# Three expert tiles beside the last batch's routing, and half-array matmuls for the last rows of the spatial product

### What is the reference?

```python
# attention, B=4 H=8 S=1152
q_pool = q.reshape(B, H, S // 2, 2, D).mean(axis=3)
attn = softmax(scale * q_pool @ k.T); x = attn @ v        # -> (4, 576, 512)
# gated MLP
h = np.maximum(x @ w_in, 0.0)                            # 1024 columns
u, v = h[..., :512], h[..., 512:]
v_n = (v - mu) / np.sqrt(var + 1e-06)
v_s = np.einsum('ts,bsd->btd', w_spatial, v_n) + b_spatial[None, :, None]
x = (u * v_s) @ w_out
# routed experts
for b in range(B):
    prev_e = -1
    for s in range(S):
        fresh_e = int(np.argmax(logits[b, s]))
        e = fresh_e if s == 0 or local_gate[b, s] < 0.5 or prev_e < 0 else prev_e
        prev_e = e
        p = softmax(logits[b, s])
        out[b, s] = p[e] * (np.maximum(x[b, s] @ w1[e], 0.0) @ w2[e])
```

### Which lines change?

Two things are changed.

1. After two batches VectorE picks the expert with most tokens so far. Its w1 and w2 are loaded and split in the mixer's last batch, in the place of expert 0's, and it takes the first place in the table. Three row tiles of it (the rows that three batches have scattered) are worked on from the end of the last projection. Pieces of the last batch's routing are put between the pieces of tile 0 on TensorE (spread, placed, counts) and VectorE (choose, rank, tiles, tag, counts). The table has a new column OFFSET: how many of these three tiles were full. The later tiles of that expert start behind them; a tile that was not full is done again. PSUM banks and a few SBUF buffers are shared between mixer and experts.
2. The last 64 rows of each batch's x are loaded twice, to partitions 0 to 63 and 64 to 127, and the last 64 rows of the spatial weights likewise. The last row tile of the spatial product then uses partitions 0 to 63 for the first 288 tokens and 64 to 127 for the second 288, in turn.

```diff
+ENTRIES = 5
+EARLY = 3
 def load_x(b):
     for t in range(QT):
         rows = rows_of(t)
-        sp.dma_start(x_in[0:rows, t], xd[b, t * P:t * P + rows]).then_inc(x_loaded[t], 16)
+        for at in range(0, P, rows):
+            sp.dma_start(x_in[at:at + rows, t], xd[b, t * P:t * P + rows]).then_inc(x_loaded[t], 16)
...
+        sp.wait_ge(s["early_ready"], 1)
+        chosen_expert = sp.value_load(early[0:1, 0:1], min_val=0, max_val=E - 1)
         sp.dma_start(stage[:].rearrange("p (k n) -> p k n", k=KD),
-                     w1.rearrange("e (k p) n -> e p k n", p=P)[0]).then_inc(s["w1_loaded0"], 16)
+                     w1.rearrange("e (k p) n -> e p k n", p=P)[chosen_expert]).then_inc(s["w1_loaded0"], 16)
...
-        def halves(out, terms):
+        def halves(out, cols):
             for half in range(2):
-                cols = slice(half * HT, (half + 1) * HT)
-                mm = three(out[:, half, 0:HT], [(a, (bh[:, cols], bl[:, cols])) for a, (bh, bl) in terms])
+                tokens = slice(half * HT, (half + 1) * HT)
+                i = 0
+                for t in range(QT - 1):
+                    for v, w in ((val_h, wsp_h), (val_h, wsp_l), (val_l, wsp_h)):
+                        nc.tensor.matmul(out[:, half, 0:HT], v[:, t, cols], w[:, t, tokens],
+                                         start=(i == 0), stop=False)
+                        i += 1
+            for i, (v, w) in enumerate(((val_h, wsp_h), (val_h, wsp_l), (val_l, wsp_h))):
+                for half in range(2):
+                    rows = slice(half * REM, (half + 1) * REM)
+                    tokens = slice(half * HT, (half + 1) * HT)
+                    mm = nc.tensor.matmul(out[:, half, 0:HT], v[rows, QT - 1, cols], w[rows, QT - 1, tokens],
+                                          start=False, stop=(i == 2))
...
-        def project(b):
+        def project(b, more):
...
+                if t == 1 and not more:
+                    pe.wait_ge(s["held_ready"], 1)
+                    nc.tensor.matmul(held_row, const("ones", E)[:, 0:E], held[:], start=True, stop=True
+                                     ).then_inc(s["held_spread"], 1)
...
             for t in range(2, QT):
+                if t == QT - 1:
+                    turn_first()
...
+    def tensor_last(pe, piece):
+        if piece == "spread":
+            spread(pe, B - 1)
+        elif piece == "placed":
+            placed(pe, B - 1)
...
+    def pick_early(dve, part):
...
+        then(nc.vector.tensor_reduce(most[:], held_row, AX.X, ALU.max))
+        then(nc.vector.scalar_tensor_tensor(out=ranked[:], in0=held_row, scalar=most[:], in1=desc,
+                                            op0=ALU.is_ge, op1=ALU.mult))
+        then(nc.vector.tensor_reduce(pick[:], ranked[:], AX.X, ALU.max))
+        then(nc.vector.tensor_scalar(pick_id[:], pick[0:1], -1.0, float(E), ALU.mult, ALU.add))
+        nc.vector.tensor_copy(early[:], pick_id[:]).then_inc(s["early_ready"], 1)
...
+    def early_offset(dve):
...
+        then(nc.vector.tensor_scalar(full_below[:], carry[:], float(1 - P), None, ALU.add))
+        then(nc.vector.tensor_scalar(full[:], const("tiles", E)[:, 0:EARLY], full_below[:], None, ALU.is_lt))
+        then(nc.vector.tensor_reduce(full_tiles[:], full[:], AX.X, ALU.add))
+        then(nc.vector.tensor_tensor(entries[:, OFFSET:OFFSET + 1], full_tiles[:], picked[:], ALU.mult))
...
 # experts, SyncE
+        for g in range(EARLY):
+            load_rows(g, chosen_expert * CAP + (g * P + 1), B - 1)
         sp.wait_ge(s["counts_ready"], 1)
         places(sp, place)
...
 # experts, TensorE
+        def tile(e, par, g, last):
+
+            pe.wait_ge(s["xt_lo"], g + 1)
+            first(par, 0, range(3 * KD)).then_inc(s["first_done"], 1)
+            if last:
+                tensor_last(pe, "spread")
+            first(par, 1, range(4))
+            turn_h(g, 0)
+            pe.wait_ge(s["result_ready"], 2 * g + 1)
+            first(par, 1, range(4, 9))
+            pe.wait_ge(s["w2_lo"], PIECES * e + PIECES)
+            first(par, 1, range(9, 3 * KD)).then_inc(s["first_done"], 1)
+            pe.wait_ge(s["ht_lo"], 2 * g + 1)
+            second(par, range(2))
+            turn_h(g, 1)
+            second(par, range(2, 4))
+            if last:
+                tensor_last(pe, "placed")
+                pe.wait_ge(s["ht_lo"], 2 * g + 2)
+                second(par, range(4, 6))
+                tensor_last(pe, "counts")
+                turn_x(pe, g + 1)
+                second(par, range(6, K2)).then_inc(s["second_done"], 1)
+            else:
+                turn_x(pe, g + 1)
+                pe.wait_ge(s["ht_lo"], 2 * g + 2)
+                second(par, range(4, K2)).then_inc(s["second_done"], 1)
...
+        pe.wait_ge(s["w1_lo"], PIECES)
+        tile(0, 0, 0, True)
+        with pe.Fori(1, EARLY) as g:
+            tile(0, 0, g, False)
         places(pe, place)
...
 # experts, VectorE
+        def between():
+            h_low(0, 0)
+            relu_b(0)
+
+        vector_last(dve, "choose")
+        vector_last(dve, "rank", between)
+        vector_last(dve, "tiles")
+        h_low(0, 1)
+        vector_last(dve, "tag")
+        vector_last(dve, "counts")
+        x_low(dve, 1)
+        finish(0)
+        with dve.Fori(1, EARLY) as g:
+            h_low(g, 0)
+            relu_b(g)
+            h_low(g, 1)
+            x_low(dve, g + 1)
+            finish(g)
         places(dve, place)
```

More of the change, by code:

```diff
@@ L40 @@
 LIST = E + 2
-TILES, BEFORE, EXPERT, IN_USE = range(4)
+TILES, BEFORE, EXPERT, IN_USE, OFFSET = range(5)
+ENTRIES = 5
+EARLY = 3
+FRONT = 16
 CAP = TOKENS + P
@@ L831, in mixer_and_routing @@
     over = sb("over", [E, TOKENS // P])
-    entries = sb("entries", [E, 4])
+    entries = sb("entries", [E, ENTRIES])
+    held = sb("held", [E, E])
+    most = sb("most", [E, 1])
+    ranked = sb("ranked", [E, E])
+    pick = sb("pick", [E, 1])
+    is_pick = sb("is_pick", [E, E])
+    order_row = sb("order_row", [E, E])
+    down = sb("down", [E, 1])
+    picked = sb("picked", [E, 1])
+    order_own = sb("order_own", [E, 1])
+    precedes = sb("precedes", [E, E])
+    pick_id = sb("pick_id", [1, 1])
+    full_below = sb("full_below", [E, 1])
+    full = sb("full", [E, EARLY])
+    full_tiles = sb("full_tiles", [E, 1])
+    left = sb("left", [E, 1])
     ahead = sb("ahead", [E, 2])
     at_place = sb("at_place", [E, LIST])
-    smalls = pb("smalls", [P, 2, 512])
+    smalls, wide, tall = banks
     small = [smalls[:, i] for i in range(2)]
     codes = smalls[0:E, :, 0:HT]
-    wide = [pb(f"wide{i}", [P, 2, 512]) for i in range(2)]
-    tall = [pb(f"tall{i}", [P, 512]) for i in range(2)]
+    held_row = wide[0][0:E, 0, 0:E]
     router_out = tall[0][:, 0:KD * 16].rearrange("p (m c) -> p m c", m=KD)[:, :, 0:E + 4]
@@ L927, in pool_program, with pool_last, spread, placed @@
             pool.sem_inc(s["y_free"], 1)
-        scatter(B - 1)
-    def tensor_program(pe):
+    def pool_last(pool):
+        for t in range(QT):
+            rows = rows_of(t)
+            if t == 0:
+                pool.wait_ge(s["y_tagged"], 3 * (B - 1) + 3 + 1)
+                pool.sem_inc(s["scatter_go"], 1)
+            pool.indirect_dma_start(
+                out=sorted_dram,
+                out_offset=bass.IndirectOffsetOnAxis(ap=slot[0:rows, t:t + 1], axis=0),
+                in_=y_last[0:rows, t, 0:ROW], in_offset=None).then_inc(s["scattered"], 16)
+    def spread(pe, b):
+        pe.wait_ge(s["code_ready"], b + 1)
+        for t in range(QT):
+            for half in range(2):
+                a, e = max(t * P, half * HT), min(t * P + rows_of(t), (half + 1) * HT)
+                if a < e:
+                    mm = nc.tensor.matmul(codes[:, half, a - half * HT:e - half * HT], code8[:, t],
+                                          ident[:, a - t * P:e - t * P], start=True, stop=True)
+        mm.then_inc(s["spread_done"], 1)
+    def placed(pe, b):
+        pe.wait_ge(s["scan_step"], RANK * (b + 1))
+        for t in range(QT):
+            mm = nc.tensor.matmul(small[0][:, 16 * t:16 * t + E + 1], place[:, t * P:(t + 1) * P],
+                                  const("pick", E), start=True, stop=True)
+        mm.then_inc(s["placed_done"], 1)
+    def tensor_program(pe, turn_first):
         def turn_x(b, t):
@@ L1010, in spatial @@
                 cols = slice(m * P, (m + 1) * P)
-                halves(wide[m % 2], [
-                    ((val_h[:, t, cols], val_l[:, t, cols]), (wsp_h[:, t], wsp_l[:, t]))
-                    for t in range(QT)]).then_inc(s["sp_done"], 1)
+                halves(wide[m % 2], cols).then_inc(s["sp_done"], 1)
         def y_part(t, ks):
@@ L1060, in router_weights @@
             mm.then_inc(s["wlogit_done"], 1)
[L1062 to L1081, removed]
         first_x(0)
@@ L1120, in tensor_program, with scalar_program @@
         project_last(B - 1)
[L1121 to L1136, removed]
+    def tensor_last(pe, piece):
```

(165 more changed lines are left out.)

354 lines of the change are left out of this document (166 added, 188 removed).

### What does the profiler show before the change?

One profiled execution on the slowest core, in us unless ns is written; L12 is line 12 of the kernel. 1 busy time (PEld: TensorE's weight loads), 2 busy tenths in 40 slices (PEclk: granted clock), 3 DMA queues, 4 the chain that ended last, 5 costly groups with the idle time before them and its releaser, 6 DMA issues.

```text
span 1193.0 us, 23668 instructions
## 1 busy us (share of the span) xinstructions
PE 1107.6 (93%) x7289; PEld 1021.8 (86%) x7290; DVE 703.8 (59%) x1322; ACT 596.1 (50%) x1165; POOL 575.5 (48%) x734
## 2 busy tenths in 40 slices
PE   7999999999999999999788999999848999799997
PEld 6999999999999999999578898989736787677785
DVE  5787878778887877877433262635623532543522
ACT  5777777777777777776141332324303411522311
POOL 5888888888888888887010001010224400450400
PEclk9999999999999999999869999999958999899999
DMA  5445544345554434433500104020246512531110
GB/s 205 130 148 157 157 137 131 103 113 155 148 157 144 135 111 111 140 108 99 169 12 1 41 1 150 0 75 10 67 164 212 173 37 68 199 109 42 35 44 23
DMA packets 68109, 125.92 MB, mean 106 GB/s; under 512 B 8238, under 2 KB 19630, under 8 KB 68080
## 3 DMA queue, kind: packets, MB, share of 16 engines
q1 hardware_dynamic: 38720, 53.01, 14.6%
q10 hardware_dynamic: 23376, 52.59, 14.4%
q0 software_dynamic: 5984, 19.95, 4.9%
HBM read 69.25 MB, written 57.33 MB: 106 GB/s over the span
## 4 chain that ended last, share of the span: by engine, by line
PE 40%; DVE 4%; DMA 3%; ACT 2%; issue 2%; POOL 0%; DVEq 0%; ACTq 0%; SPq 0%; POOLq 0%
PE second_ps L1648 10%; PE first_ps L1640 8%; PE wide L951 7%; PE tall L951 5%; PE tall L1020 3%; PE smalls L1020 2%; PE ht_ps L1632 1%; DMA w_raw<-moe_w 1%; DMA rows_in<-sorted_tokens 1%; PE xt_ps L1625 1%; DVE spatial_l L1306 1%; DVE val L1302 1%; ACT spatial_h L1170 1%; PE tall L1058 1%; DVE w_l L1777 1%
## 5 line engine op out<-in xcount | busy, mean ns | idle before, releaser
L679 DVE TENSOR_SCALAR_CACHE_REDUCE probs<-scores 128x1152 f32<-128x1152 f32 x144 | 195.5, 1357 | 86.5 <-PE scores L497 86.4
L497 PE MATMUL scores<-k_t,q_t 128*128 128x384 f32 x960 | 198.6, 345 | 2.2 <-DVE q_t L692 0.8
L646 ACT CAST pt_h<-ring 128x384 fp32r<-128x384 f32 x288 | 138.7, 482 | 95.9 <-PE ring L504 93.6
L504 PE MATMUL ring<-consts,probs 128*128 128x128 f32 x1296 | 181.0, 273 | 1.1 <-DVE pt_l L743 1.1
L607 ACT ACTIVATE probs<-probs,neg_max 128x1152 f32<-128x1152 f32 x144 | 181.0, 1257 | 0.4 <-DVE probs L679 0.3
L522 PE MATMUL acc<-pt_h,v_parts 128*128 128x256 f32 (+1 forms) x576 | 170.8, 318 | 7.3 <-POOL pt_l L352 6.8
L497 PEld LDWEIGHTS scores<-k_t,q_t 128*128 128x128 f32 x960 | 164.5, 191 | 3.6 <-DVE probs L679 1.4
L522 PE MATMUL acc<-pt_l,v_parts 128*128 128x256 f32 (+1 forms) x576 | 157.2, 295 | 0.0
L504 PEld LDWEIGHTS ring<-consts,probs 128*128 128x128 f32 x1296 | 151.8, 142 | 3.7 <-DVE pt_l L743 2.5
L352 POOL TENSOR_TENSOR pt_l<-mid,pt_h 128x384 fp32r<-128x384 f32 x144 | 145.4, 1009 | 11.8
L743 DVE TENSOR_TENSOR pt_l<-ring,pt_h 128x384 fp32r<-128x384 f32 x288 | 145.7, 547 | 0.0
(11 more groups left out here) (229 smaller groups left out, 2500.1 us busy)
## 6 DMA issues: line engine op xcount, KB each, us to landing
sorted_tokens<-pad_row ACTq DMA_DIRECT2D x16, 2570.0 KB, 11.6
x_and_u<-moe_w POOLq DMA_DIRECT2D x10, 1024.0 KB, 6.1
k_nat<-k SPq DMA_DIRECT2D x32, 288.0 KB, 2.8
v_nat<-v SPq DMA_DIRECT2D x32, 288.0 KB, 4.5
q_nat<-q SPq DMA_DIRECT2D x32, 256.0 KB, 3.0
w_raw<-moe_w ACTq DMA_DIRECT2D x3, 2048.0 KB, 11.3
rows_in<-sorted_tokens SPq DMA_DIRECT2D x23, 257.0 KB, 2.7
x_heads<-x_pair SPq DMA_DIRECT2D x16, 256.0 KB, 2.1
```

The source lines that it names most:

```text
L497: mm = nc.tensor.matmul(scores[:, c, 0:CK], q_t[:, side, n + par], k_t[par][:, c * CK:(c + 1) * CK], start=(i == 0), stop=(i == len(terms) ...
L504: mm = nc.tensor.transpose(ring[c][:, i * P:(i + 1) * P], probs[n % 3][:, c, i * P:(i + 1) * P], ident)
L646: nc.scalar.copy(pt_h[:, 3 * c:3 * c + 3, n * P:(n + 1) * P], ring[c][:, 0:CK].rearrange("p (i r) -> p i r", i=3)).then_inc(s["high_done"], 1)
L679: nc.vector.tensor_scalar(probs[n % 3][:], scores[:, :, 0:CK], -0.5 * DH ** -0.5, None, ALU.mult, ALU.min, accum_out=neg_max[:, n % 3:n % ...
```

### What were the times without the change?

| | us |
|---|---|
| median of three runs | 1193.81 |
| lowest, highest | 1193.77, 1196.24 |
| the profiled execution's own time | 1194.69 |
| its span | 1193.0 |
| TensorE matmuls busy | 1107.6 (93%) |
| VectorE busy | 703.8 (59%) |
| ScalarE busy | 596.1 (50%) |
| GpSimd busy | 575.5 (48%) |

### What happened to the run time?

New time over old: 0.976, so faster.

The changed kernel took 1163.73 us (median of four runs, 1163.05 to 1164.26), against 1193.79 for the kernel before (1190.02 to 1196.24): a ratio of 0.976 with a 95% interval of 0.9739 to 0.9781, 30 us less. Measured again on another chip, it took 1166.14 us (1164.19 to 1168.49) against 1192.53, a ratio of 0.9768 (0.9755 to 0.9782), 26 us less. The forecast was 1159 us with a range of 1151 to 1170.

What follows compares the result with a forecast made beforehand. TensorE was taken to bound the expert stage, except in the serial chain after the last projection, where it has almost nothing to do. Sum: 1193.8 - 32.4 - 4 + 2 = 1159.4 us; predicted 1159, range 1151 to 1170.

Steps and rivals of the forecast that it cites:

- The rival that the weight stall in tile 0 was the main cost: Expert stage, kernel before: splitting the second expert's weights behind tile 0 gives 9 us or more, 1185 or less; no chance given.
- The term for the early tiles, 32.4 us: Start of the expert stage: the activation copy in tile 3 comes at 912.8 instead of 945.24 us, 32.4 us less.
- The question whether tiles would be done twice: Chosen expert: about 7 tiles, so three full after three batches; total stays 22. Otherwise three tiles done twice cost 37 us.
- The half-array matmuls, 4 us: Spatial product: 3 of 30 matmuls go for each of 16 products, 6.2 us; 4 counted, as pairs may not overlap fully.
- The 2 us set aside for the clock and for waits: Tile 0 of the expert stage: 2 us added for a lower clock or waits inside it.

### Why was the prediction right, and which terms were off?

**The main cause.** The expert stage no longer starts behind a serial chain. Before, TensorE had 5.11 us of matmuls in the 25.9 us between the last projection and the first expert tile, and tile 0 then took 23.6 us at a clock of 0.72. Now tile 0, with the whole routing between its pieces, takes 18.7 us at a clock of 1.00, and tiles 1 and 2 follow at 12.3 and 12.8 us. From the end of the projection to the last tile the traces show 26 to 28 us less, of the 26 to 30 us that the medians show. The terms can be read from the traces: the chain itself gives 25.9 us, less the 6.4 by which the routing makes tile 0 longer than a plain tile (18.7 against 12.3). The low clock and the late start behind the chain give 2.4 and 1.1 us. That is 23 us. The other part of the long tile 0 before is a wait of 4.9 us behind ScalarE, which split the next expert's weights into their high and low parts and had waited for them, and 2.6 us of low clock after it; a part of these 7.5 us is paid back later.

**What each piece of the overlap hides.** With the routing put back in front of tile 0, and everything else as changed, the kernel took 1174.49 us: 9 us more by its trace, 10.5 by the ratios. With only one early tile instead of three it took 1181.72 us, 15.6 more than the changed kernel beside it (18 by the ratios); TensorE then waited 19.1 us for the rows of tile 1. So about a third of the gain is the routing chain inside tile 0, and most of the rest is the scatter, the row load and the weight load behind tiles 1 and 2. The two runs undo different pieces, and their costs together come to 25 to 28 us, close to the whole. No run undid both at once, so that they add up is not shown. Nor was the new order of the experts tried alone; both runs keep it, and their sum leaves it a few microseconds at most.

**The rival that the weight stall in tile 0 was the main cost falls.** At 7.5 us in the trace it is a quarter of the gain. With that split put behind the tile in the kernel before, the time fell by 2.5 us only (ratio 0.9979, 0.9962 to 0.9997), as the stall then moved into tile 1, which took 18.8 us. So this run is a weaker test than its name says, and the bound from the trace is what rules the rival out.

**The term for the early tiles, 32.4 us, was right where it was taken and too large for the end.** In every tile ScalarE copies the next tile's rows, which serves as a mark. The prediction compared this copy in tile 3 of both kernels, 86.8 us behind the projection before against an estimated 54.4 after. Measured: 53.7. It had 18.5 us for tile 0, without a working, and 18.7 was measured. It had 12.33 for a plain tile, and tiles 1 and 2 took 12.3 and 12.8; the stretch up to the copy in tile 3 took 10.0 instead of 11.2. But by that copy the kernel before had gone through two weight splits, in tiles 0 and 2, with the delays that they cause in their own tile and the next. The changed kernel had only begun its first, in tile 3, which cost 0.7 us there. A split makes the following copy late: 922.33 - 908.25 = 14.1 us where a plain tile has 12.3. The changed kernel pays in tiles 4 and 7 to 9, and 5 of the 33 us are given back. The comparison should have been made where the same work lies behind both, at the last tile: 27.7 us (25.8 in the second profile of the changed kernel).

**The question whether tiles would be done twice was answered rightly from the trace.** The order of weight splits gave about seven tiles for the largest expert, and the chosen one did have seven; there are 22 tiles in both kernels.

**The half-array matmuls, 4 us, were sized wrongly.** The prediction counted that three of 30 matmuls per product hide, 6.2 us, and kept 4 for poor overlap. The overlap is nearly as good as it can be: with both halves on the same 64 rows a batch takes 64.93 us instead of 63.43, and 1.56 is the most that twelve hidden matmuls can give. But going from matmuls over 128 rows to pairs over 64 and back adds about 0.1 us at each of four steps, 0.4 us per product, and three hidden matmuls give back 3 x 0.13 = 0.4: a batch takes 63.43 us against 63.55 before. With this part undone the whole kernel took 1168.32 us (ratio 0.9787) against 1166.14 (0.9768): 2 us at best guess, with neither 0 nor 4 ruled out, and only 0.6 us of it seen in the batches. By the Trainium skill ("TensorE: Matmul & The Clock Gate", Part 3: Packing small matmuls) matmuls on different row groups run at the same time and a pack costs about one matmul plus 4 ns per further tile. The starts of the pairs agree with it, but the steps of 0.22 to 0.24 us at entry and exit are not in that model, and here they decide.

**The 2 us set aside for the clock and for waits were needed, though hardly for that.** The granted clock was 1.00 in tile 0 (0.91 in the second profile, where the copy in tile 0 came 0.9 us later behind the projection). They paid for something else too: the last projection itself got longer, 854.56 - 839.95 = 14.6 us from the last gate copy against 858.49 - 845.13 = 13.4 (14.0 in the second profile), since the first rows are transposed inside it (0.66 us of TensorE) and their load was waited for (0.4 us).

**How near it was.** The two terms that were off, by 5 to 7 us and by 2 to 4, both promised too much. The forecast of 1159 us was 4.7 and 7.1 us below the two measured medians, and it was the width of the range that took this in.

### What carries over to other kernels?

A serial chain of small steps between two stages costs its full length and also the clock of what follows it: a tile behind 13 us of routing took 14.7 us at a clock of 0.83 instead of 12.3 at 1.00. Work of the next stage whose input is already certain can be brought forward between the chain's steps, and one needs enough of it to cover the whole chain up to the last transfer: one tile, of 18.7 us with the routing in it, left 19 us of waiting here, three left none. When a gain is read at a mark in two traces, the mark has to have the same work behind it in both. And matmuls saved by using two halves of the array at once have to be more than the three per product here, which only paid for going into the form and out of it; that a longer run of pairs would pay was not tried.

### What did the runs show that was not expected?

- The last scatter and the first row load took 2.63 and 2.72 us with nothing large beside them. With one early tile they took 8.72 and 5.74 us, with 4 MB of weight loads on the way: 2 MB issued 2.4 us before the scatter and two loads of 1 MB just behind it. The kernel before had held the weights back until the first rows were there. By the Trainium skill ("DMA: Bandwidth & Descriptors", Queues, rings and completion order) each DMA engine goes round its queues packet by packet; that small transfers got two to three times longer beside large ones agrees with it. In the changed kernel the same crowding occurs: the DMA share is 0.98 beside tile 1, the five scatters took 8.8 us at the median (3.5 before), and the row load issued at 873.68 took 8.39. Two tiles cover it.
- Two matmuls over 64 rows at 0 and 64 start together, and cost 0.13 us as a pair once running. Entering the form and leaving it adds about 0.1 us at each of four steps (0.22, 0.24, 0.23 and 0.24 us where a plain step is 0.13).
- Dependent waits of VectorE between pieces of a tile cost little: tile 0 with the routing between its pieces, a chain of 13 us when it stands by itself, took only 6.4 us more than a plain tile, 4.4 of them busy with more matmuls.
